# The opening of a fused attention and two-MLP kernel: V's means on GpSimd, four early units, new order

### What does this kernel compute?

```python
# attention
k_sum = k.reshape(B, H, nb, block, D).max(axis=3)
v_sum = v.reshape(B, H, nb, block, D).mean(axis=3)
scores_l = scale * np.matmul(q, k.transpose(0, 1, 3, 2))
pos = np.arange(S)
mask_l = np.abs(pos[:, None] - pos[None, :]) < window
scores_s = scale * np.einsum('bhsd,bhnd->bhsn', q, k_sum)
scores_s = scores_s + np.log(block)
scores_l_m = np.where(mask_l, scores_l, -1000000000.0)
scores_all = np.concatenate([scores_l_m, scores_s], axis=-1)
scores_all = scores_all - np.max(scores_all, axis=-1, keepdims=True)
a = np.exp(scores_all)
a = a / (np.sum(a, axis=-1, keepdims=True) + 1e-09)
v_all = np.concatenate([v, v_sum], axis=2)
return np.matmul(a, v_all).astype(np.float32)
...
# the gated MLP on x, the attention's rows
rms = np.sqrt(np.mean(x * x, axis=-1, keepdims=True) + 1e-06)
xn = x / rms * rms_g
g = xn @ w_gate
silu = g * (1.0 / (1.0 + np.exp(-g)))
val = xn @ w_val
return (silu * val @ w_out).astype(np.float32)
...
# the second MLP on its result
h = x @ w_in
r = np.maximum(h, 0.0)
g = s * (r * r) + b
return (g @ w_out).astype(np.float32)
```

### What does the change do?

- `EARLY` goes from 3 to 4. With an even number the banks of the later stages turn by `FREE = 0` and not by 2.
- V's means: V is loaded as 96 rows of 8 tokens for each head; GpSimd adds the 8 tokens in three passes (`add_v`), and one matmul for each pair of heads with a 96-row `pool_mat` follows. ACT copies the means to one buffer, and DVE from there to the other (`copy_means`).
- DVE's half of `order_k` goes to GpSimd, in between the building of the masks.
- `scores` issues two pairs of heads together into one pair of banks, with one semaphore step.
- `rms_scale` of DVE becomes `times_g` on DVE, which needs only the squares' sum to have been taken, and `scale_x` on ACT, which waits for the inverse root too; GpSimd adds the epsilon.
- The opening's lists are reordered on all engines, and the order of the first DMAs, and the steps of the later attention and of K and V of batch 1 are moved. The lists of ACT and DVE are left out here: they hold the same calls in a new order beside the new functions.

```diff
-EARLY = 3
+EARLY = 4
...
+    VG = 8
+    VP = S // VG
...
-    SETUP = 17
+    FREE = 2 * (EARLY % 2)
+    MASKS, SETUP = 10, 17
...
 
-    Q_AT, X_AT, RMS_AT = 0, 2, 12
-    S_AT, T_AT, PV_AT = (2, 3, 4, 5), (5, 6, 7, 8), (6, 7, 8, 9)
-
-    BASES = ((1, 13, 27, 38), (0, 12, 24, 36), ())
-    ORDER_AT, K_AT, V_MEAN_AT = (12, 14, 21, 22), (20, 21, 22, 23), (28, 28, 30, 30)
+    Q_AT, X_AT = 0, 2
+    S_AT, M_AT, E_AT = (2, 4), (2, 3, 4, 5), (3, 4, 5, 6)
+    T_AT, PV_AT = (5, 6, 7, 8), (6, 7, 8, 9)
+    NORM_AT, RSTD_AT, SCALE_AT = 10, 11, 12
+
+    BASES = ((5, 16, 27, 38), (0, 12, 24, 36), ())
+    ORDER_AT, K_AT = (4, 6, 14, 15), (13, 14, 15, 16)
+    SUMS_AT, V_SUM_AT, V_MEAN_AT = 22, (18, 19, 20, 21), 27
 
...
-        kv_tok = [sb(f"kv_tok{j}", [P, 2, G * D]) for j in range(NPAIR)]
+        kv_tok = [sb(f"kv_tok{j}", [P, 2, VG * D]) for j in range(NPAIR)]
...
-        pool_mat = sb("pool_mat", [P, G, P])
+        pool_mat = sb("pool_mat", [P, P])
...
             load_k(0, 2)
             load_k(0, 3)
-            for j in range(NPAIR):
-                load_v_whole(0, j)
+            load_v_whole(0, 0)
+            load_v_whole(0, 1)
             sp.wait_ge(zeros_done, ZEROS)
             load_v(0)
+            load_v_whole(0, 2)
+            load_v_whole(0, 3)
             load_q(1)
+            load_v(1)
+            load_slot(0)
             sp.dma_start(g_bc[:, :], rms_g.partition_broadcast(P)).then_inc(consts_in, 16)
+            load_q(2)
+            load_slot(1)
             sp.dma_start(s_col[:, :], s2.partition_broadcast(P)).then_inc(consts_in, 16)
             sp.dma_start(b_col[:, :], b2.partition_broadcast(P)).then_inc(consts_in, 16)
-            load_v(1)
-            load_slot(0)
-            load_q(2)
-            load_slot(1)
             load_slot(2)
-            load_q(3)
             load_v(2)
             load_slot(3)
+            load_q(3)
...
                 for g in range(G):
                     last = pe.transpose(banks[g % 2][:, g // 2 * P:(g // 2 + 1) * P], k_rows[j % 2][:, g, :], ident[:, :])
                 last.then_inc(k_turned, 1)
 
-            def mean_v(b, j):
-                pe.wait_ge(kv_loaded[j], 16 * (2 * b + 2))
-                for g in range(G):
-                    last = pe.matmul(O[:, j * P:(j + 1) * P], pool_mat[:, g, :], kv_tok[j][:, :, g * D:(g + 1) * D],
-                                     start=(g == 0), stop=(g == G - 1))
-                last.then_inc(v_summed, 1)
+            def mean_v(b):
+                for j in range(NPAIR):
+                    pe.wait_ge(v_added, 3 * (NPAIR * b + j + 1))
+                    pe.matmul(O[:, j * P:(j + 1) * P], pool_mat[0:VP, :], kv_tok[j][0:VP, :, 0:D],
+                              start=True, stop=True).then_inc(v_summed, 1)
 
             def turn_q(tau, bank):
...
-
-                if j == 0:
+            def scores(tau, g, banks):
+
+                if g == 0:
                     pe.wait_ge(q_ready, tau + 1)
                 if tau == 0:
-                    pe.wait_ge(ksum_ready, j + 1)
-                if tau >= TILES and j == 0:
+                    pe.wait_ge(ksum_ready, 2 * g + 2)
+                if tau >= TILES and g == 0:
                     pe.wait_ge(sums_placed, tau // PER_B + 1)
                     pe.wait_ge(k_win_ready, tau - TILES + 1)
                 at = tau % PER_B * P
-                for e in range(2):
-                    rows = slice(e * D, (e + 1) * D)
-                    if tau < TILES:
-                        pe.matmul(banks[e][:, 0:LW], qT[tau % 2][rows, j, :], kT[rows, j, at:at + LW], start=True, stop=True)
-                        last = pe.matmul(banks[e][:, LW:SW], qT[tau % 2][rows, j, :], ksumT[rows, j, :], start=True, stop=True)
-                    else:
-                        last = pe.matmul(banks[e][:, 0:SW], qT[tau % 2][rows, j, :], k_win[rows, j, :], start=True, stop=True)
+                for j in (2 * g, 2 * g + 1):
+                    for e in range(2):
+                        rows, c0 = slice(e * D, (e + 1) * D), j % 2 * SW
+                        if tau < TILES:
+                            pe.matmul(banks[e][:, c0:c0 + LW], qT[tau % 2][rows, j, :], kT[rows, j, at:at + LW],
+                                      start=True, stop=True)
+                            last = pe.matmul(banks[e][:, c0 + LW:c0 + SW], qT[tau % 2][rows, j, :], ksumT[rows, j, :],
+                                             start=True, stop=True)
+                        else:
+                            last = pe.matmul(banks[e][:, c0:c0 + SW], qT[tau % 2][rows, j, :], k_win[rows, j, :],
+                                             start=True, stop=True)
...
-                    pe.wait_ge(vsum_ready, tau // PER_B + 1)
+                    pe.wait_ge((vsum_ready, vsum_copied)[tau % 2], tau // PER_B + 1)
...
-                        pe.wait_ge(masked, NPAIR * PER_B)
+                        pe.wait_ge(masked, NPAIR * (PER_B - 1))
                         pe.wait_ge(kT_act, NPAIR + j)
                         pe.wait_ge(kT_dve, NPAIR + j)
...
             pe.wait_ge(kT_act, 1)
             pe.wait_ge(kT_dve, 1)
+            turn_k(0, 2, M[0:2])
             early_scores(0, 0)
-            turn_k(0, 2, M[0:2])
             pe.wait_ge(kT_act, 2)
             pe.wait_ge(kT_dve, 2)
             turn_k(0, 3, M[2:4])
-            pe.wait_ge(kT_act, 3)
-            pe.wait_ge(kT_dve, 3)
-            early_scores(0, 1)
-            early_scores(0, 2)
+            early_turn(0, 0)
             pe.wait_ge(kT_act, 4)
             pe.wait_ge(kT_dve, 4)
-            early_turn(0, 0)
-            early_scores(0, 3)
+            early_scores(0, 1)
+            pe.wait_ge(setup_done, SETUP)
...
             early_turn(0, 1)
+            early_turn(0, 2)
             turn_q(1, X_BANK)
+            pv(0, 0)
+            pv(0, 1)
+            early_turn(0, 3)
             early_scores(1, 0)
-            pe.wait_ge(setup_done, SETUP)
-            for j in range(NPAIR):
-                mean_v(0, j)
-            pv(0, 0)
-            early_turn(0, 2)
-            pv(0, 1)
+            pv(0, 2)
             early_scores(1, 1)
-            early_turn(0, 3)
-            pv(0, 2)
-            early_scores(1, 2)
             pv(0, 3)
             early_turn(1, 0)
-            early_scores(1, 3)
-            early_turn(1, 1)
             pe.wait_ge(q_ready, 2)
             turn_q(2, X_BANK)
+            early_turn(1, 1)
             pv(1, 0)
+            early_turn(1, 2)
+            pv(1, 1)
+            early_turn(1, 3)
+            early_scores(2, 0)
+            pv(1, 2)
+            pv(1, 3)
             pe.wait_ge(q_ready, 3)
             turn_x(0, X_BANK)
-            early_turn(1, 2)
-            pv(1, 1)
-            early_scores(2, 0)
-            early_turn(1, 3)
-            pv(1, 2)
             early_scores(2, 1)
-            pv(1, 3)
-            early_scores(2, 2)
             early_turn(2, 0)
-            early_scores(2, 3)
             early_turn(2, 1)
             pv(2, 0)
+            early_turn(2, 2)
+            pv(2, 1)
             pe.wait_ge(x1_lo_ready, 1)
             turn_x(1, X_BANK)
-            early_turn(2, 2)
-            pv(2, 1)
             early_turn(2, 3)
-            early_quarters(0, 1)
+            pv(2, 2)
             pe.wait_ge(pT_odd, 6)
             turn_q(3, PT)
-            pv(2, 2)
-            early_quarters(1, 2)
+            pv(2, 3)
+            early_quarters(0, 1)
             early_scores(3, 0)
-            pv(2, 3)
-            early_quarters(2, 3)
+            early_quarters(1, 4)
             early_scores(3, 1)
-            early_quarters(3, 4)
-            early_scores(3, 2)
-            early_quarters(4, 5)
             early_turn(3, 0)
-            early_scores(3, 3)
-            early_quarters(5, 6)
+            early_quarters(4, 6)
             early_turn(3, 1)
             pv(3, 0)
...
                 act.wait_ge(kv_loaded[j], 16 * (2 * b + 1))
                 after(act, k_turned, NPAIR * b + j - 1)
-                src = kv_tok[j][:, :, :].rearrange("p h (g d) -> p g h d", g=G)
...
-                for buf in range(2):
-                    even, odd = slice(EVEN_SUMS, EVEN_SUMS + NB), slice(ODD_SUMS, ODD_SUMS + NB)
-                    act.activation(v_b[buf][even, :, 0, :], means[even, :, 0, :], ACT.Copy)
-                    last = act.activation(v_a[buf][odd, 1:H:2, :], means[odd, :, 1, :], ACT.Copy)
-                last.then_inc(vsum_ready, 1)
+                even, odd = slice(EVEN_SUMS, EVEN_SUMS + NB), slice(ODD_SUMS, ODD_SUMS + NB)
+                act.activation(v_b[0][even, :, 0, :], means[even, :, 0, :], ACT.Copy)
+                act.activation(v_a[0][odd, 1:H:2, :], means[odd, :, 1, :], ACT.Copy).then_inc(vsum_ready, 1)
...
-                               accum_out=sum_sq[:, :]).then_inc(sumsq_ready, 1)
+                               scale=float(DM) ** -0.5, accum_out=mean_sq[:, :]).then_inc(meansq_ready, 1)
+
```

(163 more changed lines are left out.)

125 lines of the change are left out of this document (64 added, 61 removed).

### Where does the old version spend its time?

The page is one execution under the profiler, slowest core; times in us unless marked ns, Lnnn a source line. Parts: engine busy times, 40 slices in busy tenths (PEclk is TensorE's granted clock), DMA queues, the critical chain, the costliest instruction groups (busy, mean ns, idle before and its releaser), DMA issues.

```text
span 707.1 us, 9164 instructions
## 1 busy us (share of the span) xinstructions
PE 681.4 (96%) x3448; PEld 564.0 (80%) x3448; DVE 382.7 (54%) x646; ACT 203.3 (29%) x481; POOL 146.7 (21%) x163
## 2 busy tenths in 40 slices
PE   5878799999999999999999999999999999999998
PEld 5868687887888888877877888888888888888886
DVE  7174476856736772246666634774236664377520
ACT  5353344344103430043344112440012220044200
POOL 3030130311422221121312222221122112221210
PEclk9799999999999999999999999999999999999999
DMA  8536224513262334343231242333343224322301
GB/s 241 124 83 182 64 80 120 132 44 82 66 177 62 115 95 116 113 130 94 60 79 53 75 145 73 116 93 119 103 134 92 76 86 123 104 89 90 119 0 60
DMA packets 124763, 70.86 MB, mean 100 GB/s; under 512 B 32944, under 2 KB 116912, under 8 KB 124720
## 3 DMA queue, kind: packets, MB, share of 16 engines
q1 hardware_dynamic: 122992, 67.13, 33.4%
q10 hardware_dynamic: 1728, 3.15, 1.2%
HBM read 67.11 MB, written 3.15 MB: 99 GB/s over the span
## 4 chain that ended last, share of the span: by engine, by line
PE 93%; DVE 3%; issue 2%; ACT 1%; DMA 1%; POOL 1%; SPq 0%; DVEq 0%; POOLq 0%; ACTq 0%
PE mlp L334 21%; PE mlp L336 20%; PE mlp L335 20%; PE scores L455 3%; PE scores L456 3%; PE scores L457 3%; PE scores L303 2%; PE attn_out L321 2%; PE attn_out L277 2%; PE turns L309 2%; PE attn_out L318 2%; PE attn_out L455 2%; PE turns L455 2%; PE attn_out L456 2%; PE turns L456 2%
## 5 line engine op out<-in xcount | busy, mean ns | idle before, releaser
L334 PE MATMUL mlp<-x_hi,w_hi 128*128 128x512 f32 (+1 forms) x504 | 200.6, 398 | 1.4 <-DVE x_lo L871 1.4
L336 PE MATMUL mlp<-x_hi,w_lo 128*128 128x512 f32 (+1 forms) x504 | 192.4, 382 | 0.0
L335 PE MATMUL mlp<-x_lo,w_hi 128*128 128x512 f32 (+1 forms) x504 | 192.1, 381 | 0.0
L1132 POOL TENSOR_SCALAR w_hi<-w_raw 128x1024 fp32r<-128x1024 f32 x108 | 124.2, 1152 | 319.9 <-PE mlp L336 232.2
L810 DVE TENSOR_TENSOR w_lo<-w_raw,w_hi 128x1024 fp32r<-128x1024 f32 x108 | 139.0, 1293 | 92.8 <-POOL w_hi L1132 92.8
L334 PEld LDWEIGHTS mlp<-x_hi,w_hi 128*128 128x128 f32 x504 | 95.6, 190 | 24.3 <-issue 7.0
L336 PEld LDWEIGHTS mlp<-x_hi,w_lo 128*128 128x128 f32 x504 | 95.4, 189 | 18.6
L335 PEld LDWEIGHTS mlp<-x_lo,w_hi 128*128 128x128 f32 x504 | 95.8, 190 | 15.7
L903 DVE SCALAR_TENSOR_TENSOR elem<-elem,s_col 128x512 f32<-128x512 f32 x48 | 43.4, 909 | 34.6 <-ACT elem L678 34.6
L334 PE MATMUL mlp<-hid_hi,w_hi 128*128 128x512 f32 x144 | 56.2, 390 | 0.0
L336 PE MATMUL mlp<-hid_hi,w_lo 128*128 128x512 f32 x144 | 56.0, 389 | 0.0
(11 more groups left out here) (113 smaller groups left out, 829.7 us busy)
## 6 DMA issues: line engine op xcount, KB each, us to landing
w_raw<-in_moe_w_in SPq DMA_DIRECT2D x48, 256.0 KB, 3.0
w_raw<-in_moe_w_out SPq DMA_DIRECT2D x48, 256.0 KB, 2.8
w_raw<-in_moe_w_gate SPq DMA_DIRECT2D x36, 256.0 KB, 3.1
w_raw<-in_moe_w_val SPq DMA_DIRECT2D x36, 256.0 KB, 3.4
w_raw<-in_moe_w_out SPq DMA_DIRECT2D x48, 192.0 KB, 2.7
kv_tok<-in_k SPq DMA_DIRECT2D x8, 384.0 KB, 5.6
q_rows<-in_q SPq DMA_DIRECT2D x12, 256.0 KB, 4.3
kv_tok<-in_v SPq DMA_DIRECT2D x8, 384.0 KB, 4.5
```

The lines of the kernel that those rows point to most:

```text
L334: pe.matmul(acc, wh, hi, start=first, stop=False)
L335: pe.matmul(acc, wh, lo, start=False, stop=False)
L336: return pe.matmul(acc, wl, hi, start=False, stop=final)
L1132: pool.tensor_scalar(w_hi[n % RING][:, :, :], w_raw[n % RING][:, :, :], 1.0, 0.0, ALU.mult, ALU.add).then_inc(w_hi_ready, 1)
```

### What were the times without the change?

| | before |
|---|---|
| median of 3 runs | 707.29 us (706.52 to 712.98) |
| profiled execution: time, span | 708.79 us, 707.1 us |
| TensorE (PE) busy | 681.4 us, 96% |
| VectorE (DVE) busy | 382.7 us, 54% |
| ScalarE (ACT) busy | 203.3 us, 29% |
| GpSimd (POOL) busy | 146.7 us, 21% |
| chain that ended last | PE 93%, DVE 3%, issue 2% |
| 0 to 140 us | PE busy 118.45 us, granted clock 0.93 |
| 140 us to the end | PE busy 562.99 of 567.00 us, granted clock 1.00 |

### Did it help?

The edit saved 2.6% of the run time.

The changed kernel takes 690.03 us (median of four runs, 688.57 to 690.74), the kernel before beside it 707.86 us (706.52 to 712.98). The ratio is 0.9738, with a 95% interval of 0.9692 to 0.9783. The forecast was 695 us, with a range of 688 to 702.

What follows compares the result with a forecast made beforehand. The prediction took TensorE to bound the kernel: 707.3 us, less 12.3 for the means of V, less 3 for the opening's idle time and clock, plus 3 of new idle time, gives 695 us, 8 times in 10 between 688 and 702.

Steps and rivals of the forecast that it cites:

- 12.3 us for the means of V: TensorE's means of V cut to 4 matmuls per batch: 7.0 us saved in the first batch, 5.3 in the second.
- idle time and clock of the opening: TensorE's opening: 2 us of idle time back from split scale and fourth early unit, 1 us from a higher clock.
- a term that was left out: Scores of two pairs of heads issued together: the prediction's sum has no term for them.
- The first batch's new wait: TensorE reaches the means early and needs all four pairs added by GpSimd, 1.4 us a pair: 3 us new idle time.
- Order copies and adds on GpSimd later hide behind TensorE: GpSimd's order copies and adds after the opening: claimed hidden behind TensorE, with no time added to the sum.
- which I take as free: Fourth early unit on TensorE: the same work cut in halves of 256 columns, claimed to cost nothing extra.
- The strongest way to be slower: TensorE stands some 8 us at the means, half clock for 30 us (+15), only 12 us saved: 718 us.

### Why was the prediction right, and where its reasons were not?

**The total was right, and by luck.** 690.03 us lies in the range of 688 to 702, and the direction was forecast. But the largest term, 12.3 us for the means of V, was worth 2 us at most; idle time and clock of the opening gave 8.8 us where 3 were counted; and a term that was left out gave 6.2 us. The errors cancelled.

**What made the kernel faster.** The main cause is not the means of V. It is shorter or better covered time of TensorE in three places, each measured by putting the old form back in the new kernel (690.03 us): scores of two pairs of heads issued together in the later attention, 6.2 us (696.24 with single pairs); the fourth early unit of stage1, 5.0 us (695.06 without it); the RMS scale in two parts, 3.8 us (693.85 in one). Together 15.0 us. The medians differ by 17.8 us, so some 3 us are left for the new order, the paired scores of the opening and the means. That remainder is a subtraction, and the parts may interact; each is uncertain by some 3 us: the opening alone, with the same code, took 3.9 us more in one profiled execution than in another. The runs of the three kernels lie above those of the new one without overlap (lowest 695.36, 693.06 and 692.91 us, against a highest of 690.74). As ratios to the kernel before that ran beside them, only the scores stand clear of the new kernel's interval (0.9785 to 0.9867 against 0.9692 to 0.9783); the other two intervals overlap it.

**The means, "12.3 together, all on the path": the step that failed.** The prediction took the means from 96 instructions of TensorE down to 4 matmuls a batch and counted all of the saving as time. The size of the work was near: the products took 8.3 us in the first batch and 5.8 in the second, and now take 2.8 and 1.1. That is 10.2 us out and not 12.3, in part because the 4 matmuls a batch are 8 instructions in the profile, in which the 96 were counted. But it isn't 10 us of time. With the products put back on TensorE the kernel took 689.74 us, the same as with the adds on GpSimd (the profiled executions were 1.7 us apart, so the part was worth 2 us at most). In the first batch TensorE stood 3.75 us for the adds, and the section shrank only from 7.3 to 6.4 us. In the second the adds cost what they saved (two points on).

**The first batch's new wait, "3 us": right in size.** It measured 3.7 us, and 1.9 to 3.5 us in the five other kernels with these adds, as the loads and TensorE's own arrival fell. The estimate under it was too low: 1.4 us for the adds of a pair, taken from a pass with one input, where they took 2.4 us (1,266 ns for 512 elements of two inputs against 606 ns for 480 of one).

**"Order copies and adds on GpSimd later hide behind TensorE": wrong, and worth 5.2 us.** In the second batch an add waited 2.55 us for its load. The high halves of a weight slot stood behind it in GpSimd's queue, so that VectorE waited 4.77 us for them and TensorE 3.77 us for a copy of VectorE, with 3 us at a clock of 0.53 after it. With the adds four or five steps later the kernel took 684.85 us. That is also 4.9 us below the 689.74 us with the products on TensorE, and no run of the one reaches the other's: with the second batch's adds placed so that they hold nothing up, moving the means is worth that, still less than half of the 12.3. GpSimd was busy a quarter of the span, and that said nothing: what counts is what stands behind a blocked instruction.

**The paired scores: a term left out.** The prediction gave them nothing, because the instructions are the same. But a group of four score instructions costs 0.73 us between products and one of eight 1.05 us, so each separate group costs 0.41 us beside its instructions. The profile before has only groups of four; they cost 0.73 us where four instructions that turn Q cost 0.44, and that could have raised the question. Sixteen groups fewer are 6.6 us by this count; 6.2 us were measured with each pair again on its own step and count.

**Idle time and clock of the opening, "2 us back, and 1 us": too low.** The fourth unit gave 5.0 us and the split scale 3.8. The filler's worth is the idle time and the half clock behind it: without it, TensorE was busy 0.63 of 5 us at 65 us, and the next 5 us had a clock of 0.70. The split scale's worth was not the wait for x, which in one operation is 1.1 us against 0.9. It was that VectorE reached a copy that TensorE needed sooner: that wait is 2.4 us in one operation against 0.8, with a clock of 0.83 against 1.00 around it.

**The unit in halves of 256 columns, "which I take as free": borne out.** At full clock such halves follow each other at 0.12 us in the new kernel, and products of 512 columns at 0.23, so two halves cost 0.01 us more than one whole. Taking the fourth unit away made the kernel slower.

**The strongest way to be slower**, 8 us at the means and 30 us at half clock behind them, did not come. The wait was 3.7 us. The clock had fallen before the means, at 15 us, after 1.8 us of waiting for probabilities, and from 25 to 30 us it was 0.99 again.

### What carries over to other kernels?

Where a saturated TensorE does small work of another kind, read from the timeline what each kind of group costs beyond its instructions: a group of scores cost 0.41 us extra here, a group of turns some 0.04, so only for the scores did joining pay. Work taken from the busiest engine is worth what its section shrinks by, waits and clock included, and the engine that takes it over must not wait for a load in front of something that the others need. When several parts are changed at once, put each old form back alone: here the part with the largest forecast was worth 2 us at most as it stood, and 4.9 us when its adds came later.

### What did the runs show of the hardware?

A separate group of score instructions (float32, 64 rows) cost TensorE 0.41 us beside 0.08 us for each instruction, between products of 512 columns (weights and data rounded to float32r). It cost as much right behind turns, 0.72 us for four, so it isn't the price of leaving the products. Turns, which are float32 too but have 128 rows, cost 0.34 us for three and 0.44 us for four, and the six instructions of a product with V 0.67 us: about 0.10 us each, with less than 0.1 us for the group. So the float32 format alone doesn't explain the 0.41 us. Whether the 64 rows or the loading of the weights does was not tried.

VectorE's subtraction of two tensors took 2.27 us beside GpSimd's adds, where its median is 1.22 us; in the kernel with later adds three more took 2.11, 1.70 and 1.62 us beside adds, without TensorE waiting for them. The adds aren't needed for it: in the kernel before, which has none, two took 2.05 us while GpSimd converted a weight slot (at 39.0 and 101.5 us). The Trainium skill, page "SBUF — State Buffer", section "SBUF: two separate sides", says that VectorE and GpSimd share a pair of ports by an exclusive lock, also for a VectorE operation with two inputs from that memory. The traces agree in direction; no run here separates the lock from other causes.

In the kernel after the granted clock fell to its lower level (0.50 of full speed, 1.2 of 2.4 GHz) at 14.9 us, after 1.77 us of waiting, and again at 110.4 us, after the 3.77 us of waiting up to 109.65 us; there products started 0.43 us apart instead of 0.23. The first fall isn't fixed by the code: in the kernel with later adds, whose opening is the same, TensorE waited as long at the same place and the clock was 1.00 all through.
